# A first stage in whole float32, with early loads, and another division of the squares between ScalarE and VectorE

## The diff under test

In the first stage, `up` and `receptance` become one float32 matmul each on unsplit weights and unsplit mixtures, and wait for the mixture itself; the splits of those mixtures go, except of the one that the first stage makes for the next stage. The filler of each slot goes. The splits of w_k and w_r move from the lead to slots 20 and 21; all fifteen splits are spread over slots 2 to 21. The raw spatial weights lie where their low parts will be written, so that GpSimd issues all their loads without waiting for splits. In the spatial stages the second square of a slot (the whole value beside its high part) is on ScalarE in slots 0 to 10 and on VectorE in the others; the division in the first stage stays.

```diff
-ACT_SQUARES = (2, 4, 5, 6, 12, 16, 20)
+ACT_SQUARES = tuple(range(11))
...
-PREPARED = ["wk", "wr", "ws0", "ws1", "ws2", "ws3", "ws4", "win", "wout", "wv", "ws5", "ws6", "ws7", "half", "bias"]
-PREP_AT = {n + 1 if n < 8 else 2 * n - 7: name for n, name in enumerate(PREPARED[2:])}
+PREPARED = ["win", "wout", "ws0", "ws1", "ws2", "ws3", "ws4", "ws5", "ws6", "ws7", "half", "bias", "wv", "wk", "wr"]
+PREP_AT = dict(zip((2, 3, 5, 6, 7, 10, 11, 13, 14, 15, 17, 18, 19, 20, 21), PREPARED))
...
-    ws_lo = [put(f"ws_lo{s}", [P, S], F32R) for s in range(FULL)]
+    raw_ws, ws_lo = zip(*[value_and_lo(f"ws{s}", [P, S]) for s in range(FULL)])
...
+    def whole_mix(kind, g):
+
+        return kind in ("lead", "first") and g < NG
...
         pool.wait_ge(sm["v_in"], 32)
-        for s in range(5):
+        for s in range(FULL):
             load_ws(s)
-        pool.wait_ge(sm["w_lo"], prepared("wk"))
-        load_ws(5)
...
             def mix_hi(G, n, g, k):
+
+                if whole_mix(kind, g):
+                    return
...
                 q_maps(0, -1)
-                prepare_hi("wk")
                 q_turned(0, n, -1, 0)
                 q_turned(0, n, -1, 1)
-                prepare_hi("wr")
                 x_out(0, n, -1)
-                mix_hi(0, n, 0, 0)
...
             def up(g, j):
+                if kind == "first":
+                    pe.wait_ge(sm["mix_b"], 2 * g + 1)
+                    mm(pb[:, 0:n], raw_wk[:, cols], mixed(kind, g, 0)[:, 0:n], start=True, stop=True) \
+                        .then_inc(sm["a_full"], 1)
+                    return
...
             def receptance(g):
+                if kind == "first":
+                    pe.wait_ge(sm["mix_b"], 2 * g + 2)
+                    mm(pb[:, 0:n], raw_wr[:, :], xr_f[:, 0:n], start=True, stop=True).then_inc(sm["a_full"], 1)
+                    return
...
                 fill(14, xr_hi)
-                pe.wait_ge(sm["w_lo"], prepared("wr"))
-                pe.wait_ge(sm["w_v"], 16)
+                for weight in ("w_k", "w_r", "w_v"):
+                    pe.wait_ge(sm[weight], 16)
                 return
...
-                if kind == "first":
-                    fill(1, wk[0])
                 if at >= DOWN_LAG or spatial:
                     down(at - DOWN_LAG)
```

More of the change, by code:

```diff
@@ L111, in k2_split @@
     return max(at + 1 - (UPS - DOWN_LAG), 0) if isinstance(i, int) and i == 0 else DOWN_LAG + (i - 1) * UPS + at + 1
-PREPARED = ["wk", "wr", "ws0", "ws1", "ws2", "ws3", "ws4", "win", "wout", "wv", "ws5", "ws6", "ws7", "half", "bias"]
-PREP_AT = {n + 1 if n < 8 else 2 * n - 7: name for n, name in enumerate(PREPARED[2:])}
-assert max(PREP_AT) < UPS - 2
+PREPARED = ["win", "wout", "ws0", "ws1", "ws2", "ws3", "ws4", "ws5", "ws6", "ws7", "half", "bias", "wv", "wk", "wr"]
+PREP_AT = dict(zip((2, 3, 5, 6, 7, 10, 11, 13, 14, 15, 17, 18, 19, 20, 21), PREPARED))
+assert len(PREP_AT) == len(PREPARED) and max(PREP_AT) < UPS - 2
 HEAD = 2
@@ L322, in build @@
     xr_f, xr_lo = value_and_lo("xr", [P, GMAX])
-    xk_first = [(put(f"xk1_{n}_hi", [P, GMAX], F32R, at=u_at + 4 * GMAX * 2 * n),
-                 put(f"xk1_{n}", [P, GMAX], F32, at=u_at + 4 * GMAX * (2 * n + 1)),
-                 put(f"xk1_{n}_lo", [P, GMAX], F32R, at=u_at + 4 * GMAX * (2 * n + 1))) for n in range(2)]
+    xk_first = [put(f"xk1_{n}", [P, GMAX], F32, at=u_at + 4 * GMAX * n) for n in range(2)]
     qraw = put("qraw", [P, GMAX], F32)
@@ L350, in build @@
     raw_win = stage("raw_win", 2, [P, FF])
-    WS_SLOT = [3, 4, 5, 6, 7, 0, 1, 2, 3]
-    raw_ws = [stage(f"raw_ws{s}", WS_SLOT[s], [P, S]) for s in range(NT)]
+    raw_half = stage("raw_half", 3, [P, S])
     raw_bias = stage("raw_bias", 4, [P, S])
@@ L385, in mix_bank, with mixed @@
         return (Sb[0], Sb[1], Q, Dn)[unit % LAST_HEAD] if kind == "last" else Sb[unit % HEAD]
[L387 to L393, removed]
+    def whole_mix(kind, g):
+        return kind in ("lead", "first") and g < NG
+    def mixed(kind, g, k):
+        return xr_f if k else xk_first[g - 1] if kind == "first" and g in (1, 2) else xk_f
     def value_tile(t):
@@ L486, in _ @@
         pool.wait_ge(sm["v_in"], 32)
-        for s in range(5):
+        for s in range(FULL):
             load_ws(s)
-        pool.wait_ge(sm["w_lo"], prepared("wk"))
-        load_ws(5)
-        pool.wait_ge(sm["w_lo"], prepared("ws0"))
         for half in range(2):
-            g_.dma_start(raw_ws[FULL][64 * half:64 * half + 64, :], wsT[FULL * P:S, :]).then_inc(sm["w_sp8"], 16)
-        pool.wait_ge(sm["w_lo"], prepared("ws1"))
+            g_.dma_start(raw_half[64 * half:64 * half + 64, :], wsT[FULL * P:S, :]).then_inc(sm["w_sp8"], 16)
         pool.wait_ge(sm["ones_set"], 2)
@@ L500, in _ @@
             g_.dma_start(raw_bias[at:at + 1, :], b_sp).then_inc(sm["w_b"], 16)
-        pool.wait_ge(sm["w_lo"], prepared("wout"))
-        load_ws(6)
-        load_ws(7)
         def norm(i):
@@ L548, in prepare_hi @@
                 act.wait_ge(sm["w_sp8"], 32)
-                made = copy(ws_both[:, :], raw_ws[FULL][:, :])
+                made = copy(ws_both[:, :], raw_half[:, :])
             elif name == "bias":
@@ L605, in mix_hi @@
             def mix_hi(G, n, g, k):
+                if whole_mix(kind, g):
+                    return
                 act.wait_ge(sm["mix_b"], 2 * G + k + 1)
-                hi, x, _ = mixture(kind, g, k)
-                copy(hi[:, 0:n], x[:, 0:n]).then_inc(sm[("xk_hi", "xr_hi")[k]], 1)
+                copy((xk_hi, xr_hi)[k][:, 0:n], mixed(kind, g, k)[:, 0:n]).then_inc(sm[("xk_hi", "xr_hi")[k]], 1)
             def relu(g, j):
@@ L787, in prepare_lo @@
             if name == "half":
-                lo, raw, hi = ws_both[64:128, :], raw_ws[FULL][64:128, :], ws_both[64:128, :]
+                lo, raw, hi = ws_both[64:128, :], raw_half[64:128, :], ws_both[64:128, :]
             elif name == "bias":
@@ L858, in mix @@
             def mix(G, n, g, k):
-                dst = mixture(kind, g, k)[1][:, 0:n]
+                dst = mixed(kind, g, k)[:, 0:n]
                 if k == 0:
@@ L868, in mix_lo @@
             def mix_lo(G, n, g, k):
-                hi, x, lo = mixture(kind, g, k)
-                dve.wait_ge(sm[("xk_hi", "xr_hi")[k]], G + 1)
-                v_.tensor_tensor(lo[:, 0:n], x[:, 0:n], f32(hi[:, 0:n]), ALU.subtract) \
+                if whole_mix(kind, g):
+                    return
+                hi, lo = ((xk_hi, xk_lo), (xr_hi, xr_lo))[k]
+                dve.wait_ge(sm[("xk_hi", "xr_hi")[k]], G + 1 - NG)
+                v_.tensor_tensor(lo[:, 0:n], mixed(kind, g, k)[:, 0:n], f32(hi[:, 0:n]), ALU.subtract) \
                   .then_inc(sm[("xk_lo", "xr_lo")[k]], 1)
@@ L975, in stages @@
                 kv_mask()
-                prepare_lo("wk")
-                prepare_lo("wr")
                 divide(0)
                 mix(0, n, 0, 0)
-                mix_lo(0, n, 0, 0)
                 return
@@ L1165, in up @@
                 pb = bank(("up", g, j))
+                cols = slice(P * j, P * j + P)
+                if kind == "first":
[3 more added lines that the diff above has]
+                    return
                 if j == 0:
[L1167 to L1170, removed]
+                    pe.wait_ge(sm["xk_lo"], (i - 1) * NG + g + 1)
+                three(pb[:, 0:n], (wk[0][:, cols], wk[1][:, cols]), (xk_hi[:, 0:n], xk_lo[:, 0:n]), True, True) \
                     .then_inc(sm["a_full"], 1)
@@ L1193, in receptance @@
                 pb = bank(("r", g))
-                pe.wait_ge(sm["xr_lo"], i * NG + g + 1)
+                if kind == "first":
+                    pe.wait_ge(sm["mix_b"], 2 * g + 2)
+                    mm(pb[:, 0:n], raw_wr[:, :], xr_f[:, 0:n], start=True, stop=True).then_inc(sm["a_full"], 1)
+                    return
+                pe.wait_ge(sm["xr_lo"], (i - 1) * NG + g + 1)
                 three(pb[:, 0:n], (wr[0][:, :], wr[1][:, :]), (xr_hi[:, 0:n], xr_lo[:, 0:n]), True, True) \
```

## The program it belongs to

```python
def _moe_ref(x, mu_k, mu_r, w_k, w_v, w_r):
    x_prev = ...                                   # x, one token later
    xk = mu_k * x + (1.0 - mu_k) * x_prev
    xr = mu_r * x + (1.0 - mu_r) * x_prev
    k = np.maximum(xk @ w_k, 0.0)                  # 128 -> 1024
    v = k * k @ w_v                                # 1024 -> 128
    r = 1.0 / (1.0 + np.exp(-(xr @ w_r)))
    return r * v

def _moe2_ref(x, w_in, w_spatial, b_spatial, w_out):
    h = np.maximum(x @ w_in, 0.0)                  # 128 -> 1024
    u, v = h[..., :512], h[..., 512:]
    v_n = (v - mean(v)) / np.sqrt(var(v) + 1e-06)  # over the 512 channels
    v_s = np.einsum('ts,bsd->btd', w_spatial, v_n) + b_spatial[None, :, None]
    return (u * v_s) @ w_out                       # 512 -> 128
```

## The kernel as it stood

| | |
|---|---|
| time, median of 3 runs | 508.95 us (508.83 to 511.29) |
| the profiled execution: its own time, and its span | 509.3 us, 507.5 us |
| TensorE (PE) busy | 476.7 us (94%) |
| VectorE (DVE) busy | 277.5 us (55%) |
| ScalarE (ACT) busy | 242.0 us (48%) |
| the chain that ended last, by engine | PE 74%, DVE 16%, issue 5%, ACT 4% |

### Profiler output for the unedited kernel

One profiled execution on the slowest core, in us unless ns is written; L12 is line 12 of the kernel. 1 busy time (PEld: TensorE's weight loads), 2 busy tenths in 40 slices (PEclk: granted clock), 3 DMA queues, 4 the chain that ended last, 5 costly groups with the idle time before them and its releaser, 6 DMA issues.

```text
span 507.5 us, 8124 instructions
## 1 busy us (share of the span) xinstructions
PE 476.7 (94%) x2835; PEld 447.0 (88%) x2835; DVE 277.5 (55%) x585; ACT 242.0 (48%) x523; POOL 52.6 (10%) x97
## 2 busy tenths in 40 slices
PE   8887989989999998999999999898899999999996
PEld 8765878978999998887999999787799998899996
DVE  4477668887242436987344333889625324852221
ACT  2398558864323434866323333786334333632221
POOL 4020001420000000321000000133000000420000
PEclk9999999999999999999999999999999999999999
DMA  8753001002000000102000000000000000000000
GB/s 258 284 163 105 0 17 57 2 2 61 1 2 31 2 17 13 57 1 61 0 0 0 31 0 15 28 0 2 0 1 0 17 17 0 14 1 1 15 17 13
DMA packets 12284, 16.57 MB, mean 33 GB/s; under 512 B 1184, under 2 KB 10272, under 8 KB 12256
## 3 DMA queue, kind: packets, MB, share of 16 engines
q1 hardware_dynamic: 10656, 10.89, 6.8%
q0 software_dynamic: 1456, 5.30, 3.1%
q10 hardware_dynamic: 144, 0.00, 0.0%
HBM read 13.96 MB, written 2.23 MB: 32 GB/s over the span
## 4 chain that ended last, share of the span: by engine, by line
PE 74%; DVE 16%; issue 5%; ACT 4%; POOL 1%; DVEq 0%; ACTq 0%; POOLq 0%
PE bank L1076 20%; PE bank L1078 18%; PE bank L1077 18%; PE bank L1115 3%; DVE vn_lo L950 2%; PE bank L1151 2%; DVE bn L932 2%; PE bank L1184 2%; PE bank L1083 2%; PE bank L1138 2%; PE bank L1239 2%; PE bank L1240 2%; DVE k L898 1%; DVE k_lo L909 1%; PE bank L1101 1%
## 5 line engine op out<-in xcount | busy, mean ns | idle before, releaser
L1076 PE MATMUL bank<-ws_hi,vn_hi 128*128 128x384 f32 (+1 forms) x384 | 128.3, 334 | 7.5 <-DVE vn_lo L950 6.1
L1078 PE MATMUL bank<-ws_hi,vn_lo 128*128 128x384 f32 (+1 forms) x384 | 126.1, 328 | 0.0
L1077 PE MATMUL bank<-ws_lo,vn_hi 128*128 128x384 f32 (+1 forms) x384 | 126.1, 328 | 0.0
L1076 PEld LDWEIGHTS bank<-ws_hi,vn_hi 128*128 128x128 f32 x384 | 72.1, 188 | 13.7 <-DVE vn_lo L950 11.0
L1077 PEld LDWEIGHTS bank<-ws_lo,vn_hi 128*128 128x128 f32 x384 | 72.2, 188 | 0.4
L1078 PEld LDWEIGHTS bank<-ws_hi,vn_lo 128*128 128x128 f32 x384 | 72.2, 188 | 0.0
L614 ACT ACTIVATE k<-bank 128x384 f32<-128x384 f32 (+1 forms) x96 | 45.1, 470 | 48.9 <-PE bank L1078 47.3
L650 ACT ACTIVATE u<-bank 128x384 f32<-128x384 f32 (+1 forms) x48 | 22.8, 474 | 74.5 <-PE bank L1078 74.2
L509 POOL TENSOR_TENSOR rstd<-mv,scalars 128x1 f32<-128x1 f32 x36 | 17.3, 480 | 363.4 <-DVE mv L936 363.4
L966 DVE TENSOR_TENSOR gt_lo<-gt,gt_hi 128x384 fp32r<-128x384 f32 (+1 forms) x48 | 25.6, 534 | 50.8 <-ACT gt_hi L525 50.7
L525 ACT ACTIVATE gt_hi<-gt 128x384 fp32r<-128x384 f32 (+1 forms) x48 | 24.3, 506 | 57.3 <-PE bank L1078 41.0
(11 more groups left out here) (127 smaller groups left out, 915.5 us busy)
## 6 DMA issues: line engine op xcount, KB each, us to landing
raw_ws<-wsT POOLq DMA_DIRECT2D x8, 544.0 KB, 6.1
kraw<-kT SPq DMA_DIRECT2D x4, 544.0 KB, 4.1
vraw<-vx SPq DMA_DIRECT2D x4, 528.0 KB, 4.3
qraw<-qT SPq DMA_DIRECT2D x8, 192.0 KB, 3.4
outT<-ob SPq DMA_DIRECT2D x8, 192.0 KB, 1.9
qraw<-qT SPq DMA_DIRECT2D x4, 160.0 KB, 2.2
outT<-ob SPq DMA_DIRECT2D x4, 160.0 KB, 1.8
raw_ws<-wsT POOLq DMA_DIRECT2D x2, 272.0 KB, 4.1
```

Source lines behind the costliest of these rows:

```text
L1076: mm(dst, w[0], x[0], start=start, stop=False)
L1077: mm(dst, w[0], x[1], start=False, stop=False)
L1078: return mm(dst, w[1], x[0], start=False, stop=stop)
```

## Measured

The kernel now needs 1.4% less time.

| | before | after |
|---|---|---|
| time, median | 509.02 us (508.83 to 511.29) | 502.3 us (501.13 to 503.12) |
| the profiled execution: time, span | 509.3, 507.5 us | 501.13, 499.4 us |
| first value projection of the spatial unit (end of the first stage) | 79.38 us | 75.88 us |
| full, full and final stage, from first value projection to the next | 120.02, 120.06, 110.59 us | 118.58, 118.64, 108.77 us |

The ratio of the times is 0.9855 (95% interval 0.983 to 0.9881). In the two profiled executions 3.5 us go in the lead and the first stage, and 1.4, 1.4 and 1.8 us in the three stages that run mixing and spatial unit side by side; the last stage is unchanged.

What follows compares the result with a forecast made beforehand. TensorE was taken to bound the whole kernel, but ScalarE the first stage's splitting and VectorE the early spatial stages. First stage and lead 3 us, squares 1.8 us: 508.95 - 3 - 1.8, about 504 us, range 497 to 511.

Steps and rivals of the forecast that it cites:

- The squares: Three spatial stages: seven early squares each go from VectorE to ScalarE, evening the two; 0.6 us a stage, 1.8 us in all.
- The feared saturation of ScalarE: Slots 0 to 10: ScalarE holds TensorE 1.5 us in each of three stages, first stage gains nothing; about 513 us; slower 0.18.
- The splits: First stage, slots 0 to 9: five splits instead of nine, 1.01 us of ScalarE each; about 4 us leave.
- The give-back: Last slots of the first stage: four splits crowd 1.16 us slots beside relu and square; 2.5 us lost.
- the 3 us forecast: First stage and lead together: about 3 us saved, mostly by the splitting.
- the missing term: Mixture splits: only the xk split ahead of the first stage was counted, 0.5 us, partly hidden by fourteen remaining fillers.
- TensorE's own work: First stage: one float32 matmul replaces three fp32r and the filler; 0.08 us a slot, at most 2 us over 24 slots.

## Review

### Why the range held and the sum behind it did not

The time fell by 6.7 us (509.02 to 502.3) where 5 were forecast, and lay in the range. That is in part luck: of the sum's terms one was far too small, one far too large, and one was missing.

**The main cause.** Two parts of the change make the gain. The other division of the squares, tried alone in the kernel before, took it from 509.19 to 504.55 us. The float32 form of the first stage, with the early loads and with the splits left where they were, took it to 504.93 us. The third part, the spreading of the weight splits, costs time: it takes the float32 form from 504.93 to 507.64 us, or to 505.9 us in the executions that kept a mean granted clock of 0.999 or more. The sum of the three is 503.0 us with the first price (509.19 - 4.64 - 4.26 + 2.71) and 501.3 us with the second; the whole, 502.3 us, lies between.

**The squares: right mechanism, size missed.** The prediction counted 0.6 us for each of three stages, because TensorE "follows closely behind" VectorE and ScalarE. With the squares alone the stages gained 1.4, 1.4 and 1.8 us. What mattered was where VectorE's backlog meets TensorE: the larger part comes at the last tile of the normalised values, in slot 11, where TensorE stood idle 0.67 us behind VectorE and the chain of waits ran through VectorE. With seven early squares gone the backlog is gone by then; up to slot 8 of a full stage nothing is gained. The feared saturation of ScalarE (busy 9.24 of 10.00 us early in a full stage) cost nothing that lasted. The Trainium skill, page "Perfetto Trace Analysis", section "Optimizing Scalar/DVE Operations", says that offloading some work to ScalarE may make sense if VectorE is saturated; the run agrees, with 4.6 us.

**The splits: the step that failed.** The prediction took the first stage's gain from spreading the weight splits: about 4 us less in the crowded slots, 2.5 us given back in the last ones. The give-back was sized well: beside the old schedule, the new one loses 2.6 us from slot 10 to the end (from 1.2 us ahead to 1.4 us behind), because VectorE splits the bias and w_v ahead of a square for which TensorE stands idle 1.20 us. The gain was not: 1.2 us and not 4. With the spreading alone in the kernel before there was no gain: 510.6 us against 509.19, and at a mean clock of 0.996 or more 508.16 to 509.14 us against 508.65 to 509.31. A full ScalarE (4.97 of 5.00 us) did not mean that a microsecond taken from it would be a microsecond of the stage: with the change ScalarE fell to 3.60 us there and VectorE, busy 4.55 us before, was busy 4.72. That the first stage and the lead nevertheless gained about the 3 us forecast (2.9 us from the last transposes of the lead to the first value projection) is luck: the gain came from the float32 form.

**The mixture splits: the missing term.** Ahead of the first slot the prediction priced one mixture split at 0.5 us, and that was right: 0.66 us. The five others it did not price. Made again beside float32 products that do not read them, all six cost 3.2 us (508.13 against 504.93 us; the one ahead of the first slot, which TensorE no longer awaits, did not delay that slot). Six subtractions of 0.56 us are 3.4 us of VectorE's time, so the run alone does not part their work from the waiting; the trace does so at one place. There VectorE stood still 1.58 us at a subtraction, for ScalarE's copy, which stood in ScalarE's own order behind two copies of attention features. Behind the subtraction stood a weight split, whose input had been ready since 40.5 us and which began only at 43.8, and then the result that lets the next group's down-projection begin, 2.64 us later than without. In the kernel before such waits came to 4.1 us in three, 1.4 us on average.

**TensorE's own work: in keeping with the prediction.** One float32 matmul was taken to cost a little less than three fp32r ones and a filler, at most 2 us in all. No run compares the two directly. Putting the fillers back beside the float32 products cost 1.5 us, of the about 4 us that 24 fillers of about 0.17 us (from one to the next matmul in the trace before) would cost if TensorE set the pace in every slot. The Trainium skill, page "FP8 and Floating Point Precision", section "TensorE Precision Notes", says that true float32 takes four passes through the array; the trace agrees, with 0.54 us for a float32 product of 320 columns against about 0.15 us between two fp32r ones.

**The early loads.** No run tried them alone, and the 4.3 us of the float32 form hold whatever they bring. In the trace before, no wait of TensorE, VectorE or ScalarE in the stretch 20 to 79 us is put down to a load; only the queue that issues loads waited for splits. So there was nothing there for them to take away; that is read from the list of waits, not shown by a run.

**The clock, and what stays open.** Of the 2.7 us that spreading costs by the medians, about 1.0 us is its own, and the rest goes with the granted clock. Four executions of the float32 form with spreading had a mean clock of 0.999 or more and took 505.9 us; six had 0.995 or 0.996 and took 508.0 us; without spreading all four had 0.998 or 0.999 and took 504.93 us. In the one of the six that was profiled the clock fell to 0.57 and then 0.74, for 2.5 us each, after a stretch in which TensorE was busy 1.00 of 2.50 us, and the first stage took 1.4 us longer, counted from slot 0, than in the kernel after without the fall. Whether spreading itself makes the clock fall more often is open: in the kernel before, 7 of 19 executions had a mean clock of 0.992 or less.

### What to carry to other kernels

On an engine that works off its queue in order, as VectorE does here, an instruction is priced by what waits behind it, not only by its own time: look for the instruction that hands over to another engine and back, and read what stands next in the queue. Move work off an engine where the chain of waits runs through it up to the moment at which the bottleneck engine really stops; work moved off a merely full engine may only show that the next one is full as well. When a change has several parts, try each alone: here two gains of 4.6 and 4.3 us hid a loss of 2.7, of which 1.0 remains when executions of like clock are compared.

### What was not expected of the hardware

The granted clock of TensorE falls in some executions of a kernel and not in others: with the new first stage and the old squares the mean clock was 0.999 or more in four executions and 0.995 or 0.996 in six, which took 2.1 us longer. In every trace that shows a fall one lies in the first stage, and traces without one show like activity there. With float32 alone TensorE was busy 1.22 of 2.50 us from 37.5 to 40 us and 2.33 in the next 2.5 us, and kept a clock of 1.00; with the spread splits it was busy 1.00 and 2.50 us, and the clock of that next stretch was 0.57. With the spreading alone it was busy 1.46 and 0.90 us, with a clock of 0.77 in the second of these stretches, and had 0.50, the lower of the two levels, for the 5 us from 42.5 us on. The kernel before had 0.45 of 2.50 us from 40 to 42.5 us, and its profiled execution kept 1.00; with the squares alone it had 0.84 there, and 0.58 and 0.74 in the next two stretches. That last fall cost almost nothing: the first stage took 58.6 us against 58.5.
